# Loading q and k two tokens to a partition, and turning them head by head

**Profile.** One profiled execution on the slowest core, in us unless ns is written; L12 is line 12 of the kernel. 1 busy time (PEld: TensorE's weight loads), 2 busy tenths in 40 slices (PEclk: granted clock), 3 DMA queues, 4 the chain that ended last, 5 costly groups with the idle time before them and its releaser, 6 DMA issues.

```text
span 901.5 us, 18748 instructions
## 1 busy us (share of the span) xinstructions
PE 876.4 (97%) x7170; PEld 792.1 (88%) x7170; DVE 646.7 (72%) x1054; ACT 460.5 (51%) x1129; POOL 263.8 (29%) x308
## 2 busy tenths in 40 slices
PE   6899999999999999999999999999999999999998
PEld 5778988898888989899888888888799999999998
DVE  4768768787666778857685545554898887979784
ACT  5667555656565554537674555545754333333331
POOL 2474355465241453550122333223510000000000
PEclk8999999999999999999999999999999999999999
DMA  9965265554644474477733333333996434354341
GB/s 194 192 147 159 73 181 162 178 173 135 176 131 133 121 231 149 155 262 286 268 114 138 129 118 129 136 140 109 352 371 237 151 102 157 96 162 140 118 141 47
DMA packets 143496, 148.56 MB, mean 165 GB/s; under 512 B 91194, under 2 KB 102970, under 8 KB 142394
## 3 DMA queue, kind: packets, MB, share of 16 engines
q1 hardware_dynamic: 130272, 102.12, 37.3%
q0 software_dynamic: 7920, 38.94, 12.5%
q10 hardware_dynamic: 5226, 6.44, 2.2%
HBM read 89.92 MB, written 57.54 MB: 164 GB/s over the span
## 4 chain that ended last, share of the span: by engine, by line
PE 83%; DMA 5%; DVE 5%; ACT 3%; POOL 2%; issue 1%; SPq 1%; ACTq 0%; POOLq 0%; DVEq 0%
PE banks L1408 25%; PE banks L1147 25%; PE banks L1099 20%; PE banks L1114 3%; PE banks L1073 3%; PE banks L1044 2%; PE banks L991 2%; PE banks L1052 2%; PE banks L1090 2%; ACT prob L1497 1%; DMA xs_raw<-x_scratch 1%; POOL x_mix L897 1%; DMA x_mix<-x_scratch 1%; DMA x_mix_scratch<-x_mix 1%; DVE prob L1806 1%
## 5 line engine op out<-in xcount | busy, mean ns | idle before, releaser
L1408 PE MATMUL banks<-vs,gs 128*128 128x256 f32 x2016 | 242.8, 283 | 0.9 <-DMA vs<-v_split_scratch 0.8
L1408 PEld LDWEIGHTS banks<-vs,gs 128*128 128x128 f32 x2016 | 242.2, 192 | 1.6 <-DVE gs L1771 1.1
L1147 PE MATMUL banks<-xs,ws 128*128 128x512 f32 x1008 | 230.6, 390 | 0.5 <-ACT part L1550 0.2
L1147 PEld LDWEIGHTS banks<-xs,ws 128*128 128x128 f32 x1008 | 188.2, 188 | 41.6 <-issue 1.9
L1728 ACT CAST gs<-gs_raw 128x1792 fp32r<-128x1792 f32 x48 | 81.4, 1697 | 124.0 <-DVE gs_raw L2104 124.0
L1099 PE MATMUL banks<-y_t,w_out 128*128 128x384 f32 x768 | 141.1, 338 | 0.0
L1099 PEld LDWEIGHTS banks<-y_t,w_out 128*128 128x128 f32 x768 | 133.1, 188 | 0.8
L1099 PE MATMUL banks<-w_in,x_t 128*128 128x512 f32 x480 | 114.8, 395 | 1.1 <-DVE solu L1853 1.1
L1099 PEld LDWEIGHTS banks<-w_in,x_t 128*128 128x128 f32 x480 | 88.7, 188 | 19.9 <-DVE solu L1853 1.3
L2104 DVE TENSOR_TENSOR gs_raw<-gs_raw 128x256 f32<-128x256 f32 x192 | 82.2, 429 | 31.8 <-DMA gs_raw<-g_scratch 26.7
L1771 DVE TENSOR_TENSOR gs<-gs_raw,gs 128x1792 fp32r<-128x1792 f32 (+2 forms) x50 | 97.5, 1953 | 0.0
(11 more groups left out here) (104 smaller groups left out, 1012.7 us busy)
## 6 DMA issues: line engine op xcount, KB each, us to landing
g_scratch<-part SPq DMA_DIRECT2D x96, 256.0 KB, 2.0
gs_raw<-g_scratch SPq DMA_DIRECT2D x45, 512.0 KB, 4.0
x_scratch<-x_out ACTq DMA_DIRECT2D x32, 192.0 KB, 3.8
out_dram<-o_stage SPq DMA_DIRECT2D x11, 512.0 KB, 5.7
q_in<-in_q_dram SPq DMA_DIRECT2D x28, 192.0 KB, 3.0
v_split_scratch<-v_split POOLq DMA_DIRECT2D x3, 1792.0 KB, 7.6
ws<-w_split_scratch SPq DMA_DIRECT2D x21, 256.0 KB, 6.2
vs<-v_split_scratch SPq DMA_DIRECT2D x3, 1792.0 KB, 10.2
```

The source lines that it names most:

```text
L1147: mm = pe.matmul(ps, ws[:, W_OF[i], a, kc, :], xs[g][X_OF[i]][:, m, kc, :], start=(fresh and x == 0), stop=(x == len(passes) - 1), skip_gr ...
L1408: mm = pe.matmul(m_ps[i][:, s, :], gs[x][:, a, G_OF[i], s * P:(s + 1) * P], vs[p][:, m, V_OF[i], :], start=(p == 0 and s == 0 and y == 0), ...
```

**Timings so far.**

| | before |
|---|---|
| time, median of 3 runs | 902.49 us (900.86 to 902.79) |
| the profiled execution: its time, its span | 903.32 us, 901.5 us |
| TensorE matmuls busy (PE) | 876.4 us, 97% of the span |
| VectorE, ScalarE, GpSimd busy | 646.7, 460.5, 263.8 us |
| mean granted TensorE clock, share of full | 0.992 |
| TensorE busy in 40 slices of 22.5 us, tenths | 6, 8, then 9 (90% or more) nearly to the end |
| DMA engines busy in the first six slices, tenths | 9, 9, 6, 5, 2, 6 |
| DMA packets over the span | 143,496, of which 91,194 under 512 B |
| the chain that ended last | TensorE 83%, DMA 5%, VectorE 5%, ScalarE 3% |

**Task.**

```python
B, H, S, D = 4, 8, 768, 64            # chunk 32, left 16, right 8, 8 memory tokens
for c in range(S // 32):
    q_c   = q[:, :, c*32:c*32+32]
    k_ctx = k[:, :, max(0, c*32-16):min(S, c*32+40)]
    k_full = concatenate([mem_k, k_ctx], axis=2)      # v_full in the same way
    scores = scale * matmul(q_c, k_full.transpose(0, 1, 3, 2))
    a = softmax(scores)
    out[:, :, c*32:c*32+32] = matmul(a, v_full)
x = out.transpose(0, 2, 1, 3).reshape(3072, 512)
x = layernorm(solu(x @ w_in), g_ln) @ w_out           # 512 -> 1024 -> 512
h = x @ w2_in                                         # 512 -> 2048
y = (h * clip(h + 3, 0, 6) / 6) @ w2_out              # -> 512
```

**Change tried.** q and k of tiles 0 to 5, and of the four tiles turned ahead, are loaded two neighbouring tokens to a partition, so that a packet holds two tokens of a head (512 B), into one half of the partitions: the even tiles in partitions 0 to 63, the odd ones in 64 to 127. The old buffers stay for the later tiles; those of tiles 0 to 5 lie over them, with one more wait at tile 6 for q and for k. In place of four transposes of two heads each, a turn is 16 matmuls, one for each head and each token of the pair, with the loaded block stationary and an identity moving. For k the moving operand is a permuted identity that VectorE copies together at the start, since the memory tokens are loaded at another place than they are wanted in. ScalarE's copies out of PSUM put the two tokens of a pair beside each other. Tiles 6 to 27 are loaded and turned as before.

```diff
-        q_raw = at("q_raw", 184, [TQ, 2, H, D], F32)
-        k_raw = at("k_raw", 188, [P, 2, H, D], F32)
+        q_two = at("q_two", 136, [P, H, 2, D], F32)
+        k_two = at("k_two", 140, [P, H, 2, D], F32)
+        order = at("order", 162.5, [P, NK // 2], F32)
+        q_raw = at("q_raw", 184, [P, H, 2, D], F32)
+        k_raw = at("k_raw", 188, [P, H, 2, D], F32)
...
+            if n < PAIRED:
+                return 2 + (1 if n < 2 else 0) + (1 if n == 0 else 0)
+            if n < PAIRED + 2:
+                return PIECES + 1
...
+        def half_of(ap, s, pairs):
+            return ap[P // 2 * s + pairs.start:P // 2 * s + pairs.stop]
+
+        def load_pairs(queue, dst, src, here, s, at_pair):
+            pairs = slice(at_pair, at_pair + src.shape[1] // 2)
+            queue.dma_start(half_of(dst, s, pairs).rearrange("p h j d -> p h (j d)"),
+                            src.rearrange("h (p j) d -> p h (j d)", j=2)).then_inc(here[s], 16)
+
+        def load_key_pairs(queue, dst, here, b, t, pieces=(0, 1)):
+            first = TQ * t - LEFT
+            for x in pieces:
+                lo, hi = (max(0, -first), 56) if x == 0 else (56, min(WIN, S - first))
+                load_pairs(queue, dst, k[b, :, first + lo:first + hi, :], here, t % 2, (lo if x == 0 else 64) // 2)
+
+        def load_memory_pairs(queue, dst, here, b, s):
+            load_pairs(queue, dst, mem_k[b], here, s, MEM.start // 2)
...
+                    load_pairs(sp, q_two, q[b, :, TQ * t:TQ * (t + 1), :], q_in_here, t % 2, 0)
+                    return
+                if n == PAIRED:
+                    sp.wait_ge(qk_turned, 2 * n - 1)
...
+                    load_key_pairs(sp, k_two, k_in_here, b, t)
+                    if t == 1:
+                        load_memory_pairs(sp, k_two, k_in_here, b, t)
+                    return
+                if n == PAIRED:
+                    sp.wait_ge(qk_turned, 2 * n)
...
-                sp.dma_start(q_raw[:, e % 2], q[B - 1, :, TQ * t:TQ * (t + 1), :].rearrange("h s d -> s h d")
-                             ).then_inc(raw_here[e % 2], 16)
+                load_pairs(sp, q_raw, q[B - 1, :, TQ * t:TQ * (t + 1), :], raw_here, e % 2, 0)
...
-                load_rows(sp, k_raw, k, raw_here, B - 1, ahead_tile(e))
+                load_key_pairs(sp, k_raw, raw_here, B - 1, ahead_tile(e))
                 if e < 2:
-                    load_memory(sp, k_raw, mem_k, raw_here, B - 1, e)
+                    load_memory_pairs(sp, k_raw, raw_here, B - 1, e)
...
+            def turn_pairs(ps, src, s, moving, turned=qk_turned):
+                width = moving.shape[1]
+                for h in range(H):
+                    rows = slice(D * (h % 2), D * (h % 2 + 1))
+                    for j in range(2):
+                        x = 2 * (h // 2) + j
+                        last = pe.matmul(ps[rows, x * width:(x + 1) * width],
+                                         half_of(src, s, slice(0, width))[:, h, j, :], moving,
+                                         start=True, stop=True, skip_group_check=True)
+                last.then_inc(turned, 1)
+
+            def q_order(s):
+                return ident[P // 2 * s:P // 2 * s + TQ // 2, P // 2 * s:P // 2 * s + TQ // 2]
+
+            def k_order(s):
+                return order[P // 2 * s:P // 2 * (s + 1), :]
...
             def turn_q(t, ps):
                 pe.wait_ge(q_in_here[t % 2], 16 * (t // 2 + 1))
-                turn(ps, q_in[:, t % 2], TQ)
+                if t < PAIRED:
+                    turn_pairs(ps, q_two, t % 2, q_order(t % 2))
+                else:
+                    turn(ps, q_in[:, t % 2], TQ)
 
             def turn_k(t, ps):
-                pe.wait_ge(k_in_here[t % 2], kv_here(0, t))
-                turn(ps, k_in[:, t % 2], NK)
+                if t == 0:
+                    pe.wait_ge(fixed_by_dve, ORDER_READY)
+                pe.wait_ge(k_in_here[t % 2], k_in_count(t))
+                if t < PAIRED:
+                    turn_pairs(ps, k_two, t % 2, k_order(t % 2))
+                else:
+                    turn(ps, k_in[:, t % 2], NK)
...
-                turn(ahead_ps, q_raw[:, e % 2], TQ, ahead_turned)
+                turn_pairs(ahead_ps, q_raw, e % 2, q_order(e % 2), ahead_turned)
 
             def turn_ahead_k(e):
-                turn(ahead_ps, k_raw[:, e % 2], NK, ahead_turned)
+                turn_pairs(ahead_ps, k_raw, e % 2, k_order(e % 2), ahead_turned)
...
+            def split_pairs(ap):
+                return ap.rearrange("p c (n j) -> p c n j", j=2)
+
+            def turned_pairs(ps, width):
+                return ps[:, 0:KD * width].rearrange("p (c j n) -> p c n j", c=KD, j=2)
...
             def copy_q(n, ps):
                 act.wait_ge(qk_turned, 2 * n + 1)
+                if n < PAIRED:
+                    nc.scalar.mul(split_pairs(q_t[:, :, :]), turned_pairs(ps[0], TQ), SCALE).then_inc(qk_copied, 1)
+                    return
                 nc.scalar.mul(q_t[:, :, :], ps[0][:, 0:KD * TQ], SCALE).then_inc(qk_copied, 1)
...
-                load_rows(act, k_in, k, k_in_here, 0, 0, (0, 1))
-                load_memory(act, k_in, mem_k, k_in_here, 0, 0)
-                load_before_start(act, k_in, k, k_in_here)
+                load_key_pairs(act, k_two, k_in_here, 0, 0, (0,))
+                load_memory_pairs(act, k_two, k_in_here, 0, 0)
+                load_pairs(act, k_two, k[0, :, 0:LEFT, :], k_in_here, 0, 0)
...
+            def order_keys():
+                dve.wait_ge(fixed_ready, IDENT_READY)
+                for s in range(2):
+                    left = P // 2 * s
+                    for to, of, cols in ((0, 0, 32), (32, 36, 12), (44, 32, 4), (48, 48, 16)):
+                        rows = slice(left, left + P // 2)
+                        last = nc.vector.tensor_copy(order[rows, to:to + cols], ident[rows, left + of:left + of + cols])
+                last.then_inc(fixed_by_dve, 1)
+
+            order_keys()
```

More of the change, by code:

```diff
@@ L79, in attention_solu_hardswish @@
     AHEAD = 4
+    PAIRED = 6
     PIECES = 4
@@ L223, in attention_solu_hardswish @@
         scores_done = sem("scores_done")
-        score_cleared = sem("score_cleared")
+        fixed_by_dve = sem("fixed_by_dve")
         score_edged = sem("score_edged")
@@ L360, in attention_solu_hardswish @@
         IDENT_READY, THREE_READY, HALF_READY = 2, 3, 4
+        ORDER_READY, SCORES_CLEARED = 1, 3
         def is_ahead(n):
@@ L369, in raw_count @@
         def raw_count(e):
-            return 16 * (PIECES * (e // 2 + 1) + e // 2 + 2)
+            return 16 * (3 * (e // 2 + 1) + 1)
         def is_joined(n):
@@ L486, in load_k @@
                     return
+                if n < PAIRED:
+                    load_key_pairs(sp, k_two, k_in_here, b, t)
[4 more added lines that the diff above has]
+                    sp.wait_ge(qk_turned, 2 * n)
+                if n < PAIRED + 2:
+                    load_rows(sp, k_in, k, k_in_here, b, t)
+                    load_memory(sp, k_in, mem_k, k_in_here, b, t)
+                    return
                 if is_joined(n):
@@ L514, in first_batch @@
                 load_q(0, 0)
-                load_rows(sp, k_in, k, k_in_here, 0, 0, (2, 3))
+                load_key_pairs(sp, k_two, k_in_here, 0, 0, (1,))
                 load_q(0, 1)
@@ L1035, in scores @@
                 if very_first:
-                    pe.wait_ge(score_cleared, 2)
+                    pe.wait_ge(fixed_by_dve, SCORES_CLEARED)
                 else:
@@ L1445, in copy_k @@
                 act.wait_ge(qk_turned, 2 * n + 2)
+                if n < PAIRED:
+                    nc.scalar.copy(split_pairs(k_t[0][:, :, :]), turned_pairs(ps[1], NK)).then_inc(qk_copied, 1)
+                    return
                 if not is_joined(n):
@@ L1459, in copy_ahead_q @@
                 act.wait_ge(ahead_turned, 2 * e + 1)
-                nc.scalar.mul(q_ahead[:, e], ahead_ps[:, 0:KD * TQ], SCALE).then_inc(ahead_copied, 1)
+                nc.scalar.mul(split_pairs(q_ahead[:, e]), turned_pairs(ahead_ps, TQ), SCALE).then_inc(ahead_copied, 1)
             def copy_ahead_k(e):
                 act.wait_ge(ahead_turned, 2 * e + 2)
-                nc.scalar.copy(k_ahead[e][:, :, :], ahead_ps[:, 0:KD * NK]).then_inc(ahead_copied, 1)
+                nc.scalar.copy(split_pairs(k_ahead[e][:, :, :]), turned_pairs(ahead_ps, NK)).then_inc(ahead_copied, 1)
             def copy_qk(n):
@@ L1774, in clear_scores @@
                 for half in range(2):
-                    nc.vector.memset(score_ps[:, HB * half:HB * (half + 1), :], MASKED).then_inc(score_cleared, 1)
+                    nc.vector.memset(score_ps[:, HB * half:HB * (half + 1), :], MASKED).then_inc(fixed_by_dve, 1)
             def max_half(n, half):
```

**Forecast.** TensorE's in-order stream was taken to bound the kernel, first-stage losses reaching the end. Terms of 2.3, 1, 1.8 and 2 us summed to 7, taken as 6: 908.5 us, range 903.5 to 914.

**After the run.** Run time went up by 1.6%.

| | before | after | ratio, 95% interval |
|---|---|---|---|
| time, median, first comparison | 901.67 us (898.53 to 902.79) | 915.58 us (912.95 to 918.33) | 1.016 (1.0114 to 1.0206) |
| time, median, second comparison | 902.47 us (899.19 to 906.74) | 917.95 us (914.37 to 918.60) | 1.0162 (1.0132 to 1.0192) |
| the profiled execution: time, span | 903.32 us, 901.5 us | 912.95 us, 911.1 us | |
| TensorE matmuls busy | 876.4 us (97%) | 891.5 us (98%) | |
| VectorE, ScalarE, GpSimd busy | 646.7, 460.5, 263.8 us | 645.0, 460.7, 262.2 us | |

The changed kernel is 1.6% slower, 14.4 and 14.6 us by the two ratios.

The account below looks back on a forecast made before the run.

Parts of the forecast that it names:

- That half the packets would bring little: First stage's q and k loads: a first k landing 1 us earlier brings little, since fillers hold TensorE until about 5 us.
- The price of a turn: Turns on TensorE: q 0.9 us, k 1.2 us, so 0.5 and 0.6 us more each, some 11 us over ten tiles.
- That the small matmuls might overlap as the score products do: Turns on TensorE: with this overlap and queues freed by halved packets, the end is about 901 us; chance of faster 0.10.
- The first 30 us: Turns of tile 2 and k turns of tiles 1 and 3 delay exponentials about 2.3 us; tile 0 loses 1 us net.
- the term that I had named but given no price: First microseconds: the turns add more TensorE time at the low clock; no size given.
- The turns ahead: Turns of the tiles ahead, between 52 and 78 us, add about 2 us.
- the turns around 40 us: Around 37 to 41 us TensorE has hardly an idle gap, so the turns there add 1.8 us.
- The last step, 7 us cut to 6 for what waits would absorb: Sum of the first stage's added times, 7 us, taken as 6 because waits on softmax absorb some.

**Why the direction was right and the size wrong.**

The forecast was 908.5 us, 6 us more than before; the kernel took 915.58 us. The main cause is TensorE's time for the turns. A turn of q went from 0.33 to 1.10 us and a turn of k from 0.44 to 1.13 us at the full clock, and there are twenty of them in a stage where TensorE's list sets the order. With the 16-matmul turns alone, and the loads as before, the kernel took 912.41 us beside 904.32 us (1.0101), and the first matmul with w_out started at 91.04 us, where it starts at 79.87 us before and at 91.48 us after the change. With the new loads kept and the turns cut to four transposes, which leave out half of the heads, it took 904.41 us beside 902.47 us (1.0021). The two shares add to 1.2 of the 1.6%; the missing 0.4% lies inside their intervals and was not traced.

**That half the packets would bring little** was right, and there was less in it than I allowed. I let the first k land 1 us earlier. It landed at 7.00 us in one trace and at 6.56 us in the other, where it had landed at 6.39 us. From 0 to 22 us a packet of the DMA queue that carries q and k took 24.5 ns before, and 48.5 and 38.5 ns after, for 1.7 and 1.6 times the bytes: the time grew as the bytes did, or faster. The Trainium skill, page "DMA: Bandwidth & Descriptors", section "Specifications", puts the least transfer for line rate at 512 B and says that a smaller one makes the DMA engine read, modify and write. By that rule the new packets should move more bytes in the same time; the traces show 2.06 MB for a share of 68.1% and 2.14 MB for 58.7%, against 2.12 MB for 60.2% before, and here the measurement decides. The new loads also write only 48 or 64 partitions where they wrote 96 or 128; whether that is what took the gain was not tried.

**The price of a turn** was mis-sized, and partly by my own subtraction. I scaled the attention products (64 stationary, 96 moving columns, 0.88 us for eight) by moving columns and got 0.9 us for q and 1.2 us for k. From these I took off 0.4 and 0.6 us, about the lengths in the timeline, which hold the last matmul's drain, where the turns hold the engine for only 0.33 and 0.44 us. With those the same rate gives 13.3 us over ten tiles and not 11 us. Measured are 1.10 and 1.13 us, so 0.77 and 0.69 us more: 14.6 us over ten tiles. A q turn moves 48 columns a matmul and a k turn 64, and yet a matmul takes 69 and 71 ns: between these two widths the price goes by the matmul and hardly by the column. It is no rule for wider ones, since the eight products of 96 columns take 0.81 us in the chain, 101 ns each. The Trainium skill, page "TensorEngine Tiling (Array Packing)", section "Instruction Overhead", says that each matmul carries about 60 cycles of overhead, so that one of few columns takes as long as one of 60. The traces agree that 48 and 64 columns cost alike. The 34 ns for each of a turn's 32 records is longer than the 25 ns that these 60 cycles would make at 2.4 GHz, an estimate from the page's figure.

**That the small matmuls might overlap as the score products do** was the way to a gain that I left open. They did not: the 48 records of the scores take 0.67 us in the chain, 14 ns each, and the 32 of a turn 1.10 us, 34 ns each.

**The first 30 us** was the term that failed most. I counted 2.3 us for the turns of tiles 1 to 3 and 1 us for tile 0, all at the full clock, and only said that a low clock would add to it. The product with w_in started 6.0 us later in one trace and 8.6 us later in the other. The chain of before, and then that of the first trace after, show where the 6.0 us arise:

```profile
9.72 2.78 ACT prob L1497 x16
...
21.69 0.85 PE banks L991 x4
22.55 1.08 PE banks L1175 x8
...
23.96 0.83 PE banks L1073 x16
```

```profile
11.81 2.79 ACT prob L1575 x16
...
25.08 1.96 PE banks L1043 x32
27.04 2.00 PE banks L1241 x8
...
29.68 1.11 PE banks L1139 x16
```

The exponentials of tile 0 start 2.1 us later; 0.6 us of this is the later landing of the first k, which I had put down as a gain, and the rest is turns. Three more turns, q and k of tile 2 and k of tile 3, make 2.15 us at the full clock. The turns so come to 3.6 us, close to the 3.3 us that I had counted. Some 1.8 us are left, and by these rows they are what the lower level cost beyond its cost before: the k turn takes 1.96 us where 1.13 us is its time at the full clock, and the fillers and the products with v behind it take 0.9 and 0.3 us more than before, though nothing in them was changed. From 12 to 30 us the granted clock adds up to 6.8 us at the lower level before the change and 13.4 us after. In the second trace of the changed kernel it is about 27 us in the first 36 us, and the product with w_in starts 2.6 us later than in the first, with the same instructions. So the term that I had named but given no price, more time at the lower level, cost about 2 us in one trace and about 5 us in the other, an estimate from these rows. With cheap turns it cost little: with the new loads and four transposes a turn the clock was at the lower level for 17 us, and the span was 901.7 us, beside 901.5 us before.

**The turns ahead** were taken as about 2 us from 52 to 78 us, with 1.8 us for the turns around 40 us. The stretch between the first matmuls of the two products grew by 5.6 and 4.9 us. With the four tiles ahead turned as before it measured 49.5 us, within 0.4 us of the kernel before, and the ratio fell from 1.0162 to 1.0075. So the eight turns ahead, 5.8 us of added time, are paid almost whole, while the turns of tiles 4 and 5 hide in waits on softmax that were there before (with the tiles ahead put back the longest of them is 1.06 us where it was 1.78 us).

**The last step, 7 us cut to 6 for what waits would absorb**, went the wrong way. At the end of the stage the traces stand 11.6 and 13.6 us later than before. The rest of the span is 2.0 and 2.5 us shorter than in the one trace of before, which is no more than that rest varies among the traces of all the kernels (818.9 to 823.6 us).

What stays open: why the lower clock lasts longer with the changed kernel, and the 3 to 6 us by which its longer executions (917 to 919 us) exceed the three at 913 to 914 us. A candidate for these is the lower level from the very start. Five of the six longer executions read a mean granted clock of 0.998 or 0.999, like the trace with the tiles ahead put back, which ran at the lower level up to about 34 us. The shorter ones read 0.985 to 0.992. It is not shown: the sixth reads 0.983, no trace of any of the six was kept, and in the kernel before the readings of 0.996 to 0.998 belong to some of the shortest executions.

**What to carry to other kernels.**

A turn or any other batch of small matmuls is priced by the number of instructions first (here 69 to 71 ns each at 48 and at 64 columns): take the time of one from rows with the same stationary width and check it against a second width before scaling by columns, and subtract like from like, both with the drain or both without it. Packets of twice the size are worth something only if the time of a packet grows less than its bytes, and only if a transfer ends a wait; here it grew as they did or faster, and one transfer stood in the chain. Where TensorE is the ordered list that everything waits for, work put into it ahead of need is paid nearly in full (4.6 to 5.3 us of 5.8 us). Where the clock is not steady, a forecast needs a term for the lower level, as the same matmuls took 1.10 us at one level and 1.98 us at the other.

**What the hardware showed that I had not expected.**

The clock of the first 35 us differs between executions of one kernel. In the first trace of the changed kernel the granted clock reads 1.00 up to 15 us and 0.50 from 18 to 30 us; in the second it reads 0.86 from 6 to 9 us and 0.50 from 9 to 33 us. Granted clock by windows (length, busy time of the engines, then granted clock, DMA share, GB/s), first before and then after the change:

```profile
12.00:15.00 3.00, 2.37 (x55) 2.22 (x56) 1.17 (x3) 0.90 (x5) 0.15 (x1) 0.60 1.15 194
15.00:18.00 3.00, 1.89 (x15) 1.70 (x13) 1.45 (x4) 1.83 (x9) 0.77 (x1) 0.83 1.02 256
18.00:21.00 3.00, 1.23 (x49) 1.09 (x50) 2.35 (x7) 1.99 (x11) 1.64 (x3) 0.73 1.01 220
21.00:24.00 3.00, 3.00 (x22) 2.89 (x23) 3.00 (x3) 0.87 (x2) 2.08 (x2) 0.70 0.86 166
```

```profile
12.00:15.00 3.00, 0.54 (x30) 0.38 (x33) 0.81 (x2) 2.59 (x16) 2.05 (x3) 1.00 1.14 165
15.00:18.00 3.00, 3.00 (x86) 2.63 (x71) 2.49 (x6) 0.49 (x1) 0.00 (x0) 0.76 1.29 188
18.00:21.00 3.00, 3.00 (x46) 2.66 (x43) 0.13 (x1) 1.35 (x6) 0.00 (x0) 0.50 1.00 248
21.00:24.00 3.00, 2.68 (x74) 2.52 (x71) 2.31 (x4) 2.38 (x13) 2.06 (x2) 0.50 0.95 154
24.00:27.00 3.00, 3.00 (x54) 2.49 (x38) 2.97 (x6) 0.87 (x2) 3.00 (x5) 0.50 0.67 162
27.00:30.00 3.00, 3.00 (x19) 2.78 (x20) 1.76 (x3) 0.00 (x0) 1.17 (x2) 0.50 0.73 211
```

After the change the clock stands at 1.2 GHz (0.50) from 18 to 30 us although TensorE is busy nearly throughout; it fell behind a stretch from 12 to 15 us in which it was busy for 0.54 us.

The column of the granted clock can miss a low stretch that begins with the execution. With the tiles ahead put back it reads 1.00:

```profile
18.00:27.00 9.00, 8.20 (x134) 7.41 (x140) 5.48 (x10) 4.22 (x19) 3.37 (x4) 1.00 0.99 194
```

and yet the turn at 17.88 us in this stretch took 1.98 us, as at the lower level elsewhere. In these traces the length of a known group was the better witness near the start.
